# Splitting a chunk's columns in four separate steps instead of one

## The chip, the cores and the metric

The kernel runs on one core of a Trainium2 chip. The metric is the device time of one execution in microseconds (us). Before the change the median of three runs is 905.37 us (904.7 to 907.11).

## The reference

Three blocks follow one another. (1) Causal attention over 4 batches, 8 heads, 576 tokens of 64 features, mixed by a gate with a memory term: `out = g * phi(q) M / (phi(q) z) + (1 - g) * softmax(q k^T / 8) v`. Its output, 2304 tokens by 512 features, is `x`. (2) A feed-forward block `x = (h * sigmoid(h)) @ w_out` with `h = x @ w_in`, 512 to 2048 to 512. (3) A second one, 512 to 1024 to 512, whose middle is `h * softmax(h)`, then a layer norm and a scale.

## The kernel before

All products are done in float32 precision by splitting each operand in a high part (rounded to the format `fp32r`) and a low part (the rest), and adding three products: high by high, high by low, low by high. So each operand of a product has to be split first: one copy on ACT (ScalarE) makes the high part, one subtraction on DVE (VectorE) or POOL (GpSimd) the low part.

Attention goes by pairs of heads, 16 pairs, each of 9 tiles of 64 queries. The program is written out as a list of steps `s`, 9 per pair (`STEPS`). In step `s` each engine does its share of that step in a fixed order: PE (TensorE) does up to two units of transposes of the probabilities (`turn`), then, from step `FIRST` = 44 on, one unit of the feed-forward block (`mlp`), then the scores of one tile, and in four of nine steps a product with the values. ACT does the exponentials (`exp_tile`), the high parts of the transposed probabilities (`unit_hi`), and other splits; DVE does the row maxima (`row_max`), the reciprocals (`sums`), the low parts (`unit_lo`), and the addition that writes a pair's result to `x_t` (`add_half`, four per pair, each raising `x_done` by one). POOL scales the probabilities (`normalise`) and does low parts of queries, values and weights. Engines wait for each other only by semaphores; within one engine the order is as written.

`x_t` holds `x` with features in the partitions: pair `p` writes feature block `p % 4` (128 features, one of `KC` = 4) of batch `p // 4`. Feed-forward units work on chunks of `CH` = 512 tokens. Chunk `c` (0, 1, 2) needs pairs `4c` to `4c + 3`, one per feature block, and starts at the steps `CHUNK_STARTS` = 44, 80 and 116. Its columns are split by `xc_high(c, k)` on ACT (lines 725 to 729) and `xc_low(c, k)` on DVE (930 to 932), one call for each feature block `k`, into `xc_hi` and `xc_lo`. In the kernel before, all four calls stand at the end of the step ahead of the chunk's start (steps 43, 79 and 115): lines 766 to 768 and 794 to 796 on ACT, 1015 to 1017 and 1046 to 1048 on DVE. `xc_high` waits for all 16 additions of the four pairs, and from chunk 1 on for the last unit of the chunk before that reads `xc_hi` (unit H15, which PE does seven steps ahead of the next chunk's start). The last addition of pair `4c + 3` stands in that same step 43, 79 or 115, ahead of the calls; those of the other three pairs are 9, 18 and 27 steps older.

On PE the chunk's first unit (`hidden`, line 1245) does 12 matmuls of 512 columns, three for each `k`, and waits for `xc_split` at `k`'s first: so the matmuls of block 0 need only the first `xc_low`, those of block 3 the fourth. Ahead of it in the same step stand the units of transposes "5" and "phi" (line 1193). A unit of transposes `u` may start when the low part of unit `u - 2` is done (the two banks alternate). After attention a fourth chunk of 768 tokens and the second block follow; they are written apart and not touched.

Of the kernel before, what the change touches and what calls it, by code (L numbers as in the profile page):

```python
# [19 lines left out]
KC = DM // P  # L20
# [7 lines left out]
STEPS = 9  # L28
# [20 lines left out]
ALONE = 4  # L49
# [25 lines left out]
FIRST = STEPS * ALONE + 8  # L75
IDLE = [13, 23, 30, 31]
CHUNK_STARTS = [FIRST + STEPS * ALONE * c for c in range(NC)]


def woven(s):  # L80


    if s < FIRST:
        return None
    c, i = divmod(s - FIRST, STEPS * ALONE)
    if c >= NC or i in IDLE:
        return None
    return c, i - sum(x < i for x in IDLE)
# [14 lines left out]
def tiles_at(step_of, s):  # L103


    return [(n // STEPS, 8 - n % STEPS) for n in range(max(s - 6, 0), min(s, STEPS * NP)) if step_of(n) == s]
# [58 lines left out]
def units_of(s):  # L165


    p, k = divmod(s, STEPS)
    both = [(p, u) if u >= 0 else (p - 1, NU + u) for u in TURN[k]] if k < STEPS else []
    return [(q, u) for q, u in both if 0 <= q < NP]  # L170


def values_of(s):


    p, k = divmod(s, STEPS)
    return (p - 1, VALUES[k]) if k in VALUES and 1 <= p <= NP else None
# [8 lines left out]
def attention_moe_moe2_kernel(nc, q_t, k_t, q_n, v_main, v_tail, m_prev, z_prev, beta,  # L186
                              w1_in, w1_out, w2_in, w2_out, g_ln, out):
    with ExitStack() as ctx:
# [119 lines left out]
        def sem(name):  # L308
            return ctx.enter_context(nc.semaphore(name))
# [11 lines left out]
        pv_done, half_done, x_done = sem("pv_done"), sem("half_done"), sem("x_done")  # L321
# [25 lines left out]
        def h_index(c, j):  # L347
            return NF1 * c + j
# [23 lines left out]
        def y_place(m, at, n):  # L372
            return x_t[:, m * TOK + at:m * TOK + at + n]
# [275 lines left out]
        def _(act):  # L649
# [20 lines left out]
            def half_up(p, i):  # L670
                act.wait_ge(pv_done, 4 * p + i + 1)
                h, lo, hi = i % 2, *((256, S) if i < 2 else (0, 256))
                src, dst = (slice(D, P), slice(0, D)) if h == 0 else (slice(0, D), slice(D, P))
                act.activation(x_half[dst, lo:hi], bank[VALUE_BANKS[h]][src, 0:hi - lo], ACT.Copy).then_inc(half_done, 1)
# [48 lines left out]
                    .then_inc(y_first, 1)  # L723

            def xc_high(c, k):
                act.wait_ge(x_done, 4 * ALONE * (c + 1))
                if c:
                    act.wait_ge(h_done, NF1 * c)
                act.activation(xc_hi[:, k], y_place(k, c * CH, CH), ACT.Copy).then_inc(xc_hi_done, 1)
# [12 lines left out]
            for s in range(FIRST):  # L742
                turns, w = units_of(s), woven(s - 1)
                for q, t in tiles_at(exp_step, s):
                    exp_tile(q, t)
                if values_of(s - 1):
                    half_up(*values_of(s - 1))
                if w and MLP[w[1]][0] == "H":
                    tanh(h_index(w[0], MLP[w[1]][1]))
                elif w and MLP[w[1]][1] == 0:  # L750
                    first_y(w[0], MLP[w[1]][2])
                if w and MLP[w[1]][0] == "H":
                    g_high(h_index(w[0], MLP[w[1]][1]))
                if turns:
                    unit_hi(*turns[0])
                if turns[1:]:
                    unit_hi(*turns[1])
                if first_pass(s) is not None:
                    w_high(first_pass(s))
                if pair_at(s, 1, 1):  # L760
                    q_high(pair_at(s, 1, 1))
                if pair_at(s, 7) is not None:
                    v_high(pair_at(s, 7))
                if pair_at(s, 5, 1):
                    phi_e(pair_at(s, 5, 1))
                if s + 1 in CHUNK_STARTS:
                    for i in range(KC):
                        xc_high((s + 1 - FIRST) // (STEPS * ALONE), i)

            for s in range(FIRST, LASTSTEP):  # L770
                turns, w = units_of(s), woven(s - 1)
                if w and MLP[w[1]][0] == "H":
                    tanh(h_index(w[0], MLP[w[1]][1]))
                elif w and MLP[w[1]][1] == 0:
                    first_y(w[0], MLP[w[1]][2])
                if turns:
                    unit_hi(*turns[0])
                for q, t in tiles_at(exp_step, s):
                    exp_tile(q, t)
                if w and MLP[w[1]][0] == "H":  # L780
                    g_high(h_index(w[0], MLP[w[1]][1]))
                if values_of(s - 1):
                    half_up(*values_of(s - 1))
                if turns[1:]:
                    unit_hi(*turns[1])
                if first_pass(s) is not None:
                    w_high(first_pass(s))
                if pair_at(s, 1, 1):
                    q_high(pair_at(s, 1, 1))
                if pair_at(s, 7) is not None:  # L790
                    v_high(pair_at(s, 7))
                if pair_at(s, 5, 1):
                    phi_e(pair_at(s, 5, 1))
                if s + 1 in CHUNK_STARTS:
                    for i in range(KC):
                        xc_high((s + 1 - FIRST) // (STEPS * ALONE), i)

            for half in range(2):
                for i in range(KC):
# [64 lines left out]
        def _(dve):  # L864
# [65 lines left out]
            def xc_low(c, k):  # L930
                dve.wait_ge(xc_hi_done, KC * c + k + 1)
                dve.tensor_tensor(xc_lo[:, k], y_place(k, c * CH, CH), xc_hi[:, k].bitcast(F32), ALU.subtract).then_inc(xc_split, 1)  # L932
# [55 lines left out]
            for s in range(FIRST):  # L988
                turns, w = units_of(s), woven(s - 1)
                if w and MLP[w[1]][0] == "H":  # L990
                    silu(h_index(w[0], MLP[w[1]][1]))
                elif w and MLP[w[1]][1]:
                    add_y(w[0], *MLP[w[1]][1:])
                if tile_of(s - 1):
                    row_max(*tile_of(s - 1))
                for q, t in tiles_at(sum_step, s):
                    if t != 1:
                        sums(q, GROUP_OF[t] - 1)
                if turns:
                    unit_lo(*turns[0])  # L1000
                if turns[1:]:
                    unit_lo(*turns[1])
                if values_of(s - 1):
                    add_half(*values_of(s - 1))
                if pair_at(s, 1) is not None:
                    phi_two(pair_at(s, 1))
                if pair_at(s, 2, 1):
                    k_high(pair_at(s, 2, 1))
                if pair_at(s, 5, 1):
                    k_low(pair_at(s, 5, 1))  # L1010
                if pair_at(s, 5, 1):
                    phi_one(pair_at(s, 5, 1))
                if first_pass(s) is not None and MLP[first_pass(s)][0] == "B":
                    w_low(first_pass(s))
                if s + 1 in CHUNK_STARTS:
                    for i in range(KC):
                        xc_low((s + 1 - FIRST) // (STEPS * ALONE), i)

            for s in range(FIRST, LASTSTEP):
                turns, w = units_of(s), woven(s - 1)  # L1020
                if tile_of(s - 1):
                    row_max(*tile_of(s - 1))
                if w and MLP[w[1]][0] == "H":
                    silu(h_index(w[0], MLP[w[1]][1]))
                elif w and MLP[w[1]][1]:
                    add_y(w[0], *MLP[w[1]][1:])
                for q, t in tiles_at(sum_step, s):
                    if t != 1:
                        sums(q, GROUP_OF[t] - 1)
                if turns:  # L1030
                    unit_lo(*turns[0])
                if values_of(s - 1):
                    add_half(*values_of(s - 1))
                if turns[1:]:
                    unit_lo(*turns[1])
                if pair_at(s, 1) is not None:
                    phi_two(pair_at(s, 1))
                if pair_at(s, 2, 1):
                    k_high(pair_at(s, 2, 1))
                if pair_at(s, 5, 1):  # L1040
                    k_low(pair_at(s, 5, 1))
                if pair_at(s, 5, 1):
                    phi_one(pair_at(s, 5, 1))
                if first_pass(s) is not None and MLP[first_pass(s)][0] == "B":
                    w_low(first_pass(s))
                if s + 1 in CHUNK_STARTS:
                    for i in range(KC):
                        xc_low((s + 1 - FIRST) // (STEPS * ALONE), i)

            for half in range(2):  # L1050
                for i in range(KC):
# [382 lines left out]
```

## Time and profile before

| | us |
|---|---|
| median of three runs | 905.37 |
| the profiled execution, its own time | 907.41 |
| its span, first to last instruction | 905.6 |
| PE busy | 858.3 (95%) |
| DVE busy | 548.7 (61%) |
| ACT busy | 422.5 (47%) |
| POOL busy | 356.8 (39%) |

A busy time is the sum over an engine's instructions. "idle before" is time in which an engine had nothing running just ahead of an instruction, with the instruction of another engine that ended it. The chain of waits follows the work that ended last back from the end; the granted clock is a share of TensorE's 2.4 GHz.

### The profile page before, as it was taken

How to read it: one execution, taken by the hardware profiler on the slowest of the kernel's cores; microseconds unless marked ns; L12 is line 12 of the kernel's file. 1: busy time of each engine (PE TensorE's matmuls, PEld its weight loads, DVE VectorE, ACT ScalarE, POOL GpSimd, SP SyncE). 2: the span in 40 equal slices, each digit the busy share in tenths (PEclk: the TensorE clock that was granted, in tenths of full speed). 3: DMA queues.
4: the chain of work that ended last, by engine and by line, in shares of the span. 5: the costliest groups of instructions: out<-in, count | busy, mean ns of one | idle time of the engine just before them, and what ended most of it. 6: DMA issues, size and time to landing. Idle time of an engine off the chain costs nothing.

```text
span 905.6 us, 13741 instructions
## 1 busy us (share of the span) xinstructions
PE 858.3 (95%) x4736; PEld 749.9 (83%) x4736; DVE 548.7 (61%) x1216; ACT 422.5 (47%) x928; POOL 356.8 (39%) x367
## 2 busy tenths in 40 slices
PE   4788799999999999999999999999998999999996
PEld 3777688888888888888888879999997888888885
DVE  6888775887775566575565533144425666666663
ACT  4777657766655645556655434334111222222221
POOL 5777657767645446455555224133110000000000
PEclk9888889999999999999999999999998999999999
DMA  5222245666655444544444337434300000000000
GB/s 167 76 66 72 85 145 200 212 207 234 230 182 170 164 140 145 175 141 147 146 150 147 109 130 304 137 117 139 118 0 1 24 23 23 23 23 23 23 24 23
DMA packets 48042, 105.64 MB, mean 117 GB/s; under 512 B 7536, under 2 KB 18800, under 8 KB 47728
## 3 DMA queue, kind: packets, MB, share of 16 engines
q1 hardware_dynamic: 47984, 104.89, 34.6%
q8 instruction: 33, 0.54, 0.2%
q14 instruction: 25, 0.20, 0.1%
HBM read 83.37 MB, written 21.50 MB: 116 GB/s over the span
## 4 chain that ended last, share of the span: by engine, by line
PE 64%; issue 25%; DVE 5%; ACT 2%; POOL 1%; DMA 1%; SPq 1%; POOLq 0%; ACTq 0%
PE banks L1245 23%; PE banks L1257 20%; PE banks L1213 9%; PE banks L1165 7%; PE banks L1193 5%; DVE pt_lo L914 1%; DVE phi L881 1%; PE banks L1371 1%; DVE neg_max L901 1%; POOL st L645 1%; DVE xc_lo L932 1%; PE banks L1168 1%; DMA z_row<-in_z_prev 1%; ACT pt_hi L667 0%; DVE k_lo L876 0%
## 5 line engine op out<-in xcount | busy, mean ns | idle before, releaser
L1257 PE MATMUL banks<-g_hi,wr 128*128 128x512 f32 (+1 forms) x640 | 196.7, 375 | 1.1 <-POOL g_lo L546 0.8
L1245 PE MATMUL banks<-xc_hi,wr 128*128 128x512 f32 x384 | 133.7, 409 | 4.1 <-DVE xc_lo L932 4.1
L1257 PEld LDWEIGHTS banks<-g_hi,wr 128*128 128x128 f32 x640 | 118.6, 188 | 15.7 <-issue 1.6
L524 POOL TENSOR_SCALAR prob<-prob,inv_sum,gate_all 128x576 f32<-128x576 f32 (+2 forms) x144 | 97.8, 681 | 70.5 <-DVE inv_sum L908 68.1
L667 ACT ACTIVATE pt_hi<-banks 128x512 fp32r<-128x512 f32 (+2 forms) x160 | 77.7, 490 | 94.2 <-PE banks L1193 93.0
L1257 PE MATMUL banks<-g_lo,wr 128*128 128x512 f32 (+1 forms) x320 | 117.8, 368 | 0.0
L901 DVE TENSOR_REDUCE neg_max<-banks 128x1 f32<-128x576 f32 (+2 forms) x144 | 69.7, 484 | 66.7 <-PE banks L1168 66.0
L542 POOL TENSOR_TENSOR g_lo<-gu,g_hi 128x512 fp32r<-128x512 f32 x48 | 62.0, 1291 | 111.6 <-ACT g_hi L711 111.5
L914 DVE TENSOR_TENSOR pt_lo<-banks,pt_hi 128x512 fp32r<-128x512 f32 (+2 forms) x160 | 86.9, 547 | 17.0 <-ACT pt_hi L667 16.3
L645 POOL TENSOR_TENSOR st<-st 128x1 f32<-128x1 f32 x18 | 9.9, 549 | 218.5 <-DVE st L1096 218.5
L1213 PE MATMUL banks<-pt_hi,vm 128*128 128x320 f32 (+4 forms) x352 | 92.0, 292 | 2.0 <-issue 1.2
L661 ACT ACTIVATE prob<-banks,neg_max 128x576 f32<-128x576 f32 (+2 forms) x144 | 75.6, 525 | 38.9 <-DVE neg_max L901 37.8
L1245 PEld LDWEIGHTS banks<-xc_hi,wr 128*128 128x128 f32 x384 | 73.4, 191 | 20.2 <-issue 4.9
L1213 PE MATMUL banks<-pt_lo,vm 128*128 128x320 f32 (+4 forms) x352 | 85.2, 288 | 0.0
L1193 PE MATMUL banks<-ident,prob 128*128 128x128 f32 x400 | 69.9, 293 | 11.8 <-DVE pt_lo L914 11.6
L1245 PE MATMUL banks<-xc_lo,wr 128*128 128x512 f32 x192 | 75.8, 395 | 0.0
L546 POOL TENSOR_TENSOR g_lo<-gu,g_hi 128x384 fp32r<-128x384 f32 x32 | 34.7, 1086 | 99.2 <-ACT g_hi L713 99.2
L1213 PEld LDWEIGHTS banks<-pt_hi,vm 128*128 128x128 f32 x352 | 68.4, 194 | 2.7 <-issue 1.9
L1165 PE MATMUL banks<-k_hi,qd_hi 128*128 128x288 f32 (+8 forms) x160 | 54.5, 340 | 16.6 <-POOL qd_lo L504 10.4
L1213 PEld LDWEIGHTS banks<-pt_lo,vm 128*128 128x128 f32 x352 | 68.0, 193 | 0.1
L1245 PE MATMUL banks<-x_hi,wr 128*128 128x384 f32 x256 | 65.7, 334 | 1.3 <-DVE x_lo L937 1.3
L1257 PEld LDWEIGHTS banks<-g_lo,wr 128*128 128x128 f32 x320 | 60.3, 188 | 6.3
(110 smaller groups left out, 1910.9 us busy)
## 6 DMA issues: line engine op xcount, KB each, us to landing
wr<-split_w SPq DMA_DIRECT2D x96, 512.0 KB, 3.3
split_w<-wr SPq DMA_DIRECT2D x32, 512.0 KB, 4.4
q_raw<-in_q_t SPq DMA_DIRECT2D x16, 288.0 KB, 2.8
k_raw<-in_k_t SPq DMA_DIRECT2D x16, 288.0 KB, 3.2
qn_raw<-in_q_n SPq DMA_DIRECT2D x16, 288.0 KB, 3.5
out<-o SPq DMA_DIRECT2D x18, 256.0 KB, 2.0
vm_raw<-in_v_main SPq DMA_DIRECT2D x16, 256.0 KB, 2.6
wr_raw<-in_w_in SPq DMA_DIRECT2D x16, 256.0 KB, 4.3
```

The costliest lines, as they stand in the source:

```text
L524: pool.tensor_scalar(pr, pr, inv_sum[p % 2][:, t:t + 1], gate_all[:, source(p), 1:2], ALU.mult, ALU.mult)\
L542: pool.tensor_tensor(g_lo[:, n % NG], gu[:, n % 2], g_hi[:, n % NG].bitcast(F32), ALU.subtract)\
L546: pool.tensor_tensor(g3_lo[:, i], gu[:, n % 2, 0:CHL], g3_hi[:, i].bitcast(F32), ALU.subtract)\
L661: act.activation(pr, sc, ACT.Exp, bias=neg_max[p % 2][:, t:t + 1], scale=1.0, accum_out=row_sum[p % 2][:, t:t + 1]).then_inc(exp_done, 1)
L667: act.activation(dst, bank[turn_bank(p, u)][:, 0:n * P].rearrange("p (j c) -> p j c", c=P), ACT.Copy)\
L901: dve.tensor_reduce(neg_max[p % 2][:, t:t + 1], sc, axis, ALU.max, negate=True).then_inc(max_done, 1)
L914: dve.tensor_tensor(dst, bank[turn_bank(p, u)][:, 0:n * P].rearrange("p (j c) -> p j c", c=P), hi.bitcast(F32), ALU.subtract).then_inc(pt_ ...
L1165: mm = pe.matmul(b[:, 0:hi - lo], q[i][:, t], k[i][:, lo:hi], start=(n == 0), stop=(n == 2 and hi < w), skip_group_check=True)
L1193: mm = pe.transpose(b[:, i * P:(i + 1) * P], a, ident[:])
L1213: mm = pe.matmul(dst, vm[:, j, h].rearrange("p s d -> p (s d)"), pt[:, block:block + n, c], start=(j == 0 and pt is pt_hi), stop=(j == 6 a ...
L1245: mm = pe.matmul(out_bank, w[:, a, k], x[:, k], start=(i == 0), stop=(i == 3 * KC - 1))
L1257: mm = pe.matmul(out_bank, w[:, a, k], g, start=(i == 0), stop=(i == 11))
```

## The change

Each of the four calls for a chunk goes to a step of its own: block `k` of the chunk that starts at step `S` is split at the end of step `S - 4 + k`, so in steps 40, 41, 42, 43 for chunk 0, 76 to 79 for chunk 1, and 112 to 115 for chunk 2. The place within the step, at its end, is the same. `xc_high(c, k)` now waits for the 4 additions of pair `4c + k` and of all pairs before it, not for those of pair `4c + 3`. Number, size and engine of all instructions are as before.

```diff
             def xc_high(c, k):
-                act.wait_ge(x_done, 4 * ALONE * (c + 1))
+                act.wait_ge(x_done, 4 * (ALONE * c + k + 1))
                 if c:
                     act.wait_ge(h_done, NF1 * c)
                 act.activation(xc_hi[:, k], y_place(k, c * CH, CH), ACT.Copy).then_inc(xc_hi_done, 1)
...
-                if s + 1 in CHUNK_STARTS:
-                    for i in range(KC):
-                        xc_high((s + 1 - FIRST) // (STEPS * ALONE), i)
+                for k in range(KC):
+                    if s + KC - k in CHUNK_STARTS:
+                        xc_high((s + KC - k - FIRST) // (STEPS * ALONE), k)
...
-                if s + 1 in CHUNK_STARTS:
-                    for i in range(KC):
-                        xc_low((s + 1 - FIRST) // (STEPS * ALONE), i)
+                for k in range(KC):
+                    if s + KC - k in CHUNK_STARTS:
+                        xc_low((s + KC - k - FIRST) // (STEPS * ALONE), k)
```

The second and the third edit stand twice each, in the loop over the steps up to 43 and in the loop from 44 on.

## Rows read from the trace of the kernel before

**Rows 1.** The page, part 1: busy time, share of the span, instructions.

```profile
PE 858.3 (95%) x4736; PEld 749.9 (83%) x4736; DVE 548.7 (61%) x1216; ACT 422.5 (47%) x928; POOL 356.8 (39%) x367
```

**Rows 2.** Waits of PE, 119 to 545 us: total us, times, longest.

```profile
PE banks L1245 <- DVE xc_lo L932: 2.1, 2, 1.0
```

**Rows 3.** Waits of PE, 60 to 119 us.

```profile
PE banks L1193 <- DVE pt_lo L914: 6.5, 5, 1.9
...
PE banks L1245 <- DVE xc_lo L932: 2.0, 1, 2.0
```

**Rows 4.** Windows: us, busy time (count) of each engine, PE clock, DMA share, GB/s.

```profile
99.00:113.40 14.40, 8.42 (x58) 6.66 (x58) 12.38 (x30) 11.86 (x28) 13.15 (x14) 0.86 0.32 113
113.40:119.60 6.20, 6.17 (x17) 4.55 (x17) 4.22 (x6) 1.80 (x5) 2.29 (x2) 0.50 0.01 5
...
245.00:261.00 16.00, 14.96 (x94) 12.98 (x92) 11.47 (x27) 9.75 (x23) 9.26 (x9) 1.00 0.68 231
```

**Rows 5.** Timeline of PE before chunk 0: start, us, instruction, idle before it.

```profile
106.83 0.63 PE L1193 MATMUL banks<-ident,prob 128*128 128x128 f32 x4 [0.37 <-DVE pt_lo L914]
...
109.70 0.87 PE L1193 MATMUL banks<-ident,prob 128*128 128x128 f32 x3 [1.92 <-DVE pt_lo L914]
110.37 1.06 PE L1193 MATMUL banks<-ident,phi 128*128 128x128 f32 x4
113.43 0.77 PE L1245 MATMUL banks<-xc_hi,wr 128*128 128x512 f32 x1 [2.00 <-DVE xc_lo L932]
```

**Rows 6.** Timeline of PE at chunk 1.

```profile
259.33 0.60 PE L1193 MATMUL banks<-ident,phi 128*128 128x128 f32 x4
260.97 0.47 PE L1245 MATMUL banks<-xc_hi,wr 128*128 128x512 f32 x1 [1.04 <-DVE xc_lo L932]
```

**Rows 7.** The chain of waits, 88 to 125 us: start, us, what.

```profile
101.99 0.40 DVE neg_max L901
...
103.31 1.79 DVE k_lo L876
105.10 0.67 DVE phi L881
...
113.43 5.79 PE banks L1245 x12
```

**Rows 8.** The chain of waits, 240 to 270 us.

```profile
260.97 2.99 PE banks L1245 x12
```

**Rows 9.** Lines 729, 932 and 876: duration in ns min/median/max, first and last start.

```profile
L729 ACT ACTIVATE xc_hi<-x_t x12: 612/619/632, 110.7 to 404.5; 128x512 fp32r<-128x512 f32 x12
...
L932 DVE TENSOR_TENSOR xc_lo<-x_t,xc_hi x12: 676/678/1969, 111.3 to 406.5; 128x512 fp32r<-128x512 f32 x12
...
L876 DVE SCALAR_TENSOR_TENSOR k_lo<-k_raw,k_hi x16: 746/750/1873, 4.9 to 468.9; 128x576 fp32r<-128x576 f32 x16
```

**Rows 10.** Timeline of DVE: the first `xc_lo` of chunks 0 and 1.

```profile
111.31 1.97 DVE L932 TENSOR_TENSOR xc_lo<-x_t,xc_hi 128x512 fp32r<-128x512 f32 x1 [0.70 <-ACT xc_hi L729]
...
259.06 1.76 DVE L932 TENSOR_TENSOR xc_lo<-x_t,xc_hi 128x512 fp32r<-128x512 f32 x1 [0.26 <-ACT xc_hi L729]
```

**Rows 11.** Timeline of POOL before chunks 0 and 1.

```profile
101.55 1.27 POOL L537 TENSOR_TENSOR wr<-wr_raw,wr 128x512 fp32r<-128x512 f32 x1 [0.51 <-ACT wr L699]
103.08 1.40 POOL L504 TENSOR_TENSOR qd_lo<-q_raw,qd_hi 64x576 fp32r<-64x576 f32 x1 [0.26 <-POOL wr L537]
...
111.33 1.40 POOL L512 TENSOR_TENSOR qn_raw<-phi,z_row 128x576 f32<-128x576 f32 x1
...
258.98 1.29 POOL L530 TENSOR_TENSOR vm<-vm_raw,vm 128x512 fp32r<-128x512 f32 x1
```

**Rows 12.** Timeline of DVE in steps 76 to 79: three of its idle places.

```profile
246.56 0.15 DVE L906 TENSOR_SCALAR inv_sum<-row_sum 128x1 f32<-128x1 f32 x1 [0.74 <-ACT prob L661]
...
254.26 0.36 DVE L901 TENSOR_REDUCE neg_max<-banks 128x1 f32<-128x192 f32 x1 [1.25 <-PE banks L1168]
...
256.68 0.15 DVE L906 TENSOR_SCALAR inv_sum<-row_sum 128x1 f32<-128x1 f32 x1 [1.47 <-ACT prob L661]
```

More of the change, by code:

```diff
@@ L793, in _ @@
                     phi_e(pair_at(s, 5, 1))
-                if s + 1 in CHUNK_STARTS:
-                    for i in range(KC):
-                        xc_high((s + 1 - FIRST) // (STEPS * ALONE), i)
+                for k in range(KC):
+                    if s + KC - k in CHUNK_STARTS:
+                        xc_high((s + KC - k - FIRST) // (STEPS * ALONE), k)
             for half in range(2):
@@ L1014, in _ @@
                     w_low(first_pass(s))
-                if s + 1 in CHUNK_STARTS:
-                    for i in range(KC):
-                        xc_low((s + 1 - FIRST) // (STEPS * ALONE), i)
+                for k in range(KC):
+                    if s + KC - k in CHUNK_STARTS:
+                        xc_low((s + KC - k - FIRST) // (STEPS * ALONE), k)
             for s in range(FIRST, LASTSTEP):
@@ L1045, in _ @@
                     w_low(first_pass(s))
-                if s + 1 in CHUNK_STARTS:
-                    for i in range(KC):
-                        xc_low((s + 1 - FIRST) // (STEPS * ALONE), i)
+                for k in range(KC):
+                    if s + KC - k in CHUNK_STARTS:
+                        xc_low((s + KC - k - FIRST) // (STEPS * ALONE), k)
             for half in range(2):
```

## The prediction

> **What bounds the kernel now.** I read the busy shares first. PE is busy 858.3 of 905.6 us [rows 1], so a change that leaves PE's work alone can only win PE's idle time, some 47 us, or time that PE spends at the lower clock. Then the waits of PE. Between 119 and 545 us, a stretch with two chunk starts in it, PE waits for `xc_lo` twice, 2.1 us in all, 1.0 at most [rows 2]. Between 60 and 119 us it waits for it once more, 2.0 us, but there it also waits 6.5 us in five places for `pt_lo`, the low parts of the transposes [rows 3]. So the three chunk starts hold 2.0 + 2.1 = 4.1 us of wait for the moved work, and they are of two kinds.
>
> The windows tell the kinds apart. Ahead of chunk 1 (245 to 261 us) PE is busy 14.96 of 16 us at clock 1.00, DVE 11.47 and ACT 9.75: PE is the bound and the others have gaps [rows 4]. Ahead of chunk 0 (99 to 113.4 us) PE is busy 8.42 of 14.4 us and DVE 12.38, ACT 11.86, POOL 13.15: DVE and its partners are the bound, PE follows them [rows 4]. The chain of waits says the same: there it runs on DVE from one instruction to the next (`neg_max` 101.99, `k_lo` 103.31, `phi` 105.10) [rows 7]. Behind chunk 0's start (113.4 to 119.6 us) the granted clock is 0.50, which is 1.2 GHz, after PE had stood still 1.92 and 2.00 us in short order [rows 4, 5]; the first unit's 12 matmuls take 5.79 us there [rows 7] against 2.99 at chunk 1 at the full clock [rows 8].
>
> **Chunks 1 and 2.** Removed: the wait of 1.04 us [rows 6], twice, 2.1 us in all [rows 2]. PE's first matmul needs only block 0's `xc_lo`, which will be done four steps early. What is late next? The fourth `xc_lo` alone stays in step 79. Its place on DVE is 259.06, where block 0's stood, and it then ends by 259.06 + 1.76 = 260.82 [rows 10]. PE comes to block 3 after nine of twelve matmuls: it starts at 260.97 - 1.04 = 259.93 and is there at 259.93 + 9/12 x 2.99 = 262.2 [rows 6, 8]. Margin 1.4 us, so that wait does not come back.
>
> Added in steps 76 to 78: three copies on ACT and three subtractions on DVE, at 0.62 and 0.68 us each [rows 9], 1.9 and 2.0 us. They delay what stands behind them on their engines: the row maximum of the next step first, thus the exponentials on ACT, and the low parts that PE's transposes ask for. DVE's idle places in these steps are 0.74, 1.25 and 1.47 us, 3.5 in all [rows 12], of which the last lies in step 79 behind all three: 2.0 fits in, and 3 x 1.97 = 5.9 us, the longest `xc_lo` seen [rows 9], would not. I take them as hidden, since PE shows no wait for DVE's or ACT's attention work in 119 to 545 us, and so has slack to each. No DMA is issued by the moved calls; SP's queue waits for none of them until the fourth chunk. POOL waits for `inv_sum`, up to a microsecond later than now, with PE not waiting for it. Term: -2.1 us (bounds: -2.1, and 0 if a new wait eats it).
>
> **Chunk 0.** Removed: the wait of 2.00 us [rows 5]. Added: three subtractions on DVE in steps 40, 41 and 42, in the very chain that sets when PE may do its transposes. Their bodies are 3 x 0.68 = 2.0 us [rows 9]. To that comes a collision. The first `xc_lo` took 1.97 us at 111.31, with POOL's subtraction over two SBUF tensors from 111.33 to 112.73 beside it, where others take 0.68 [rows 9, 10, 11]; chunk 1's took 1.76 beside POOL's at 258.98 to 260.27 [rows 10, 11]. So DVE gets through when POOL's instruction ends: 112.73 + 0.68 = 113.4, 260.27 + 0.68 = 260.95, both within 0.15 us of what was measured.
>
> The Trainium skill (SBUF — State Buffer, section "SBUF: two separate sides") has this as a rule: DVE with two SBUF inputs and a GpSimd instruction share a port pair under an exclusive lock, and the loser "fully blocks". By that rule an early `xc_lo` pays for whatever POOL has just begun. The trace agrees with 1.97 against 0.68 [rows 9].
>
> Block 0's copy would run on ACT at about 101.4 and be there at 102.0; POOL's `wr` stands from 101.55 to 102.82 [rows 11], so DVE waits 0.8 us and ends at 103.5. `k_lo`, in the next step, had 1.87 us beside POOL's `qd_lo` of 103.08 to 104.48, against 0.75 free [rows 9, 11]: 1.1 us of blocking. Moved back by 1.5 us it meets the end of that and the next POOL instruction; I estimate 0.7 us of blocking there, 0.4 less. Delay of the chain: 2.0 + 0.8 - 0.4 = 2.4 us. PE's transposes "5" wait for that chain (1.92 us before 109.70 for `pt_lo` [rows 5]), so they start at 112.1, the "phi" transposes behind them, and PE is at the feed-forward unit 2.4 us later than now: it is there at 113.43 - 2.00 = 111.43 now and at 113.8 then, and waits no more. So the wait of 2.00 is exchanged for 2.4 of lateness: +0.4 us.
>
> The clock gives some back. PE's unbroken run begins at 113.43 now and brings the clock up by 119.6; it would begin with the transposes at 112.1, 1.3 us earlier. If the clock rises as much earlier, 1.3 us at half speed are done at full speed, 0.6 us saved. Term for chunk 0: +0.4 - 0.6 = -0.2 us. Bounds: the wait goes, nothing is late and the clock never falls, -2.00 - (5.79 - 2.99) = -4.8 us; or each early `xc_lo` costs the longest row, 3 x 1.97 - 2.00 = +3.9 us. I take the value worked out from the rows of steps 40 and 41, -0.2, near the middle of these ends.
>
> **Sum.** -2.1 - 0.2 = -2.3 us. The profiled execution took 907.41 us around a span of 905.6, so its span would be 903.3. Its time is 2.0 us above the median of the runs shown, 905.37; the difference carried to that median gives 903.1 us. The change is 0.25%. About 0.3% (2.7 us) is what a measurement of this kernel can tell from no change, so the likeliest outcome lies just inside of it.
>
> **The rivals.**
>
> *The whole wait goes.* If the steps 40 to 42 have room, all 4.1 us go: 901.3 us, and down to 898.5 (905.37 - 2.1 - 4.8) if the clock stays up. For it: the 0.70 us of DVE idle ahead of `xc_lo` [rows 10] and ACT's 2.5 idle us in that window [rows 4]. Against it: the unbroken DVE pieces in the chain [rows 7] and only 2.0 idle us in 14.4 on DVE.
>
> *Nothing is gained.* The added work in steps 76 to 78 meets POOL as at chunk 0 and pushes a row maximum or `pt_lo` past PE's slack, so that a new wait of about 1 us on a transpose or a score takes the place of the 1.04: 905.4 us, or 905.2 with chunk 0's term. Against it: 3.5 us of idle places for 2.0 of work [rows 12].
>
> *Slower: the port.* Each early `xc_lo` of chunk 0 starts just behind a POOL instruction and takes 1.97 us. The chain ahead of PE's transposes is then 5.9 us late, 3.9 net of the wait, less 2.1 at the other chunks: +1.8 us, 907.2. It decides from a chain 4.1 us late, or 1.4 us for each `xc_lo`. For it: POOL is busy 13.15 of 14.4 us in this window [rows 4]. Against it: a subtraction that starts while DVE holds the port waits on POOL's side, and a later DVE chain may as well miss POOL. A longer PE idle time ahead of the transposes (1.92 now) would also keep the clock low for longer.
>
> **How the numbers follow.** My forecast 0.55, the whole wait 0.20, nothing gained 0.14, the port 0.11. Faster by over 0.3% is below 902.65: nearly all of the first rival, 0.19, and 0.4 of my forecast's own spread (901.9 to 904.6, from chunk 0's clock and blocking), 0.22: 0.41. Slower by over 0.3% is above 908.1: part of the last rival, with the runs' own scatter (904.7 to 907.11) 0.06. Same: 0.53. The range of 8 in 10 leaves out the far ends of the first and the last rival: 900.6 to 905.8.
>
> **What would show it.** Right: in the waits of PE no `xc_lo` row above 0.1 us; at chunks 1 and 2 PE's "phi" transposes are followed at once by the feed-forward unit; in steps 40 to 42 the chain still runs on DVE, and the idle time ahead of PE's transposes "6" and "5" (0.37 and 1.92 us now [rows 5]) grows by some 2 us together; some early `xc_lo` above 1.2 us with a POOL instruction beside it. The rise of the clock behind chunk 0 comes up to 1.3 us earlier than 119.6. Wrong: the idle time ahead of these transposes does not grow, so DVE had room there; or PE shows waits in 245 to 261 us for `pt_lo` or `prob`; or the clock in 113.4 to 119.6 is 1.00, which would be worth up to 2.8 us more than I count; or the loss at chunk 0 reaches 4 us.

## The result and the profile after

| | before | after |
|---|---|---|
| median | 906.59 us (14 runs, 903.35 to 909.32) | 902.72 us (14 runs, 898.7 to 905.0) |
| profiled execution | 907.41 us, span 905.6 | 900.24 us, span 898.4 |

The ratio is 0.9956, 95% interval [0.994, 0.9973]: some 4.0 us faster (2.4 to 5.4). The forecast was 2.3 us faster with a change inside 0.3% as the likeliest class; the time lies in the forecast's range, and the gain is about 1.7 times the forecast. That 902.72 stands so near to the forecast's 903.1 is in part luck: the forecast started from a median of three runs, 905.37, and the median of 14 runs of the same kernel is 1.2 us higher. The scatter of each kernel is several us wide, so a difference of two single executions (here 7.2 us) says little. Below, times are therefore taken from a landmark of the same profile: PE's scores of step 40, which stand ahead of everything that the change moves. They start at 100.73 us before and at 98.52 after; these 2.2 us are not the change's.

Waits of PE from 119 to 545 us, after (columns as in [rows 2]). The row for `xc_lo` is gone [rows 2], and no other took its place:

```profile
PE banks L1245 <- DVE x_lo L937: 1.3, 1, 1.3
PE banks L1257 <- POOL g_lo L542: 0.3, 1, 0.3
```

Waits of PE from 60 to 119 us, after. `xc_lo` is gone here too, and the wait for `pt_lo` has not grown but shrunk, from 6.5 to 5.3 us [rows 3]:

```profile
PE banks L1165 <- ACT prob L661: 5.4, 4, 2.7
PE banks L1193 <- DVE pt_lo L914: 5.3, 4, 1.7
```

Timeline of PE at chunk 1, after: the "phi" transposes, then the feed-forward unit at once.

```profile
254.88 0.60 PE L1193 MATMUL banks<-ident,phi 128*128 128x128 f32 x4
255.24 0.47 PE L1245 MATMUL banks<-xc_hi,wr 128*128 128x512 f32 x1
```

From start to start this is 0.36 us, where it was 260.97 - 259.33 = 1.64 [rows 6]. Chunk 1 wins 1.28 us, and chunk 2 shows the same two numbers. The idle time read before was 1.04: a wait is counted from the modelled end of the transposes, and the next matmul can start while they still drain.

Timeline of PE before chunk 0, after. The reader is to compare distances from step 40's scores with those of before:

```profile
98.52 0.41 PE L1165 MATMUL banks<-k_hi,qd_hi 128*128 128x320 f32 x1 [1.07 <-ACT prob L661]
...
109.50 0.87 PE L1193 MATMUL banks<-ident,prob 128*128 128x128 f32 x3 [1.17 <-DVE pt_lo L914]
110.17 1.06 PE L1193 MATMUL banks<-ident,phi 128*128 128x128 f32 x4
110.88 0.78 PE L1245 MATMUL banks<-xc_hi,wr 128*128 128x512 f32 x1
```

The transposes "5" come 10.98 us behind the scores (109.50 - 98.52); they came 8.97 behind (109.70 [rows 5] less 100.73). So the way to them has grown by 2.0 us. The feed-forward unit comes 12.36 us behind, against 12.70: of the wait of 2.00 us only 0.3 is left as gain. The chain of waits shows where the 2.0 us went:

```profile
99.81 1.35 DVE xc_lo L932
...
102.41 0.66 DVE k_lo L876
103.07 0.67 DVE phi L881
103.74 0.60 DVE xc_lo L932
...
105.58 1.22 DVE xc_lo L932
...
111.23 3.77 PE banks L1245 x12
```

All three early subtractions are links of the chain, 3.2 us in all, and `k_lo` has become 1.13 us shorter (1.79 [rows 7]), since POOL's `qd_lo` (the row at 100.87 below) is all but done when `k_lo` starts at 102.4. The last row is the second half of the story: chunk 0's first unit takes 3.77 us in the chain instead of 5.79 [rows 7]. Windows of the kernel after (columns as in [rows 4]) show where the granted clock was at its lower level:

```profile
102.00:104.00 2.00, 1.04 (x6) 0.76 (x6) 2.00 (x4) 1.95 (x7) 1.90 (x2) 0.76 0.00 0
104.00:106.00 2.00, 2.00 (x11) 2.00 (x11) 1.97 (x7) 1.45 (x4) 1.92 (x2) 0.50 0.00 0
...
112.00:114.00 2.00, 2.00 (x8) 1.58 (x7) 1.97 (x3) 0.30 (x2) 0.80 (x1) 0.68 0.04 16
114.00:116.00 2.00, 2.00 (x13) 1.69 (x12) 1.33 (x4) 2.00 (x7) 0.76 (x1) 1.00 0.00 0
```

It fell at about 103.0 (a mean of 0.76 over two microseconds) and rose at about 113.3, in the middle of the first unit. Windows of the kernel before:

```profile
108.00:110.00 2.00, 0.29 (x2) 0.33 (x3) 1.30 (x3) 1.98 (x4) 2.00 (x3) 0.85 0.61 166
...
118.00:120.00 2.00, 2.00 (x9) 1.66 (x9) 0.38 (x3) 0.60 (x1) 1.28 (x1) 0.59 0.00 0
```

The same reading gives a fall at 109.4 and a rise at 119.6, behind that unit. So the low stretch is 10.2 us long in both profiles, and counted from step 40's scores it begins and ends some 4.1 us earlier after the change. It begins at 4.5 us, and PE's idle time ahead of the transposes "5" is shorter for that (1.17 us against 1.92): at the lower clock PE needs longer for the work before them.

Not all of the unit's shorter time is the clock's. From the unit's first matmul to the scores behind it the kernel before takes 5.59 us (113.43 to 119.02) and the changed one 3.96 (110.88 to 114.84), which is 1.6 us less. In the kernel before POOL held up the second subtraction of chunk 0 too, and two of the unit's matmuls take 1.19 us from start to start (114.42 to 115.61) where two others at the same clock take 0.85 (116.04 to 116.89). So some 0.3 of the 1.6 us is a wait inside the unit. Timelines of POOL and DVE, kernel before:

```profile
112.69 1.72 POOL L530 TENSOR_TENSOR vm<-vm_raw,vm 128x512 fp32r<-128x512 f32 x1
```

```profile
113.21 1.75 DVE L932 TENSOR_TENSOR xc_lo<-x_t,xc_hi 128x512 fp32r<-128x512 f32 x1
```

POOL pays as well. In the changed kernel its scaling of the probabilities, started at 102.55, waits while DVE does `k_lo`, `phi` and `xc_lo` in a row:

```profile
100.87 1.58 POOL L504 TENSOR_TENSOR qd_lo<-q_raw,qd_hi 64x576 fp32r<-64x576 f32 x1 [0.26 <-POOL wr L537]
102.55 2.22 POOL L524 TENSOR_SCALAR prob<-prob,inv_sum,gate_all 128x448 f32<-128x448 f32 x1
```

The Trainium skill (SBUF — State Buffer, "SBUF: two separate sides") says of the shared port pair that whoever starts first holds it for the whole instruction and the other blocks; the trace shows it in both directions, 1.35 us for a subtraction of 0.68 and 2.22 for a scaling that takes 0.72 at the same size elsewhere.

At the end of the first unit (scores of step 44) the changed kernel stands 16.32 us behind step 40's scores and the kernel before 18.29. So this profile has 2.0 us from chunk 0, 2 x 1.28 = 2.6 from chunks 1 and 2, and 0.5 from stretches that are not the change's, beside the 2.2 ahead of step 40.

### The profile page after: what moved, and what is told of

It is laid out like the page before. It is cut to its first block, busy times and chain, and to the rows that moved or that the text cites. A ratio compares the mean times of both kernels' runs of the same rounds, so it can differ in the third digit from the quotient of the medians.

```text
span 898.4 us, 13741 instructions
## 1 busy us (share of the span) xinstructions
PE 854.5 (95%) x4736; PEld 747.8 (83%) x4736; DVE 547.8 (61%) x1216; ACT 422.4 (47%) x928; POOL 359.5 (40%) x367
## 4 chain that ended last, share of the span: by engine, by line
PE 65%; issue 25%; DVE 4%; ACT 2%; POOL 1%; DMA 1%; SPq 1%; POOLq 0%; ACTq 0%
PE banks L1245 22%; PE banks L1257 20%; PE banks L1213 9%; PE banks L1165 6%; PE banks L1193 6%; DVE pt_lo L914 1%; PE banks L1371 1%; DVE phi L881 1%; DVE neg_max L901 1%; POOL st L645 1%; DMA z_row<-in_z_prev 1%; PE banks L1168 1%; ACT pt_hi L667 0%; DVE xc_lo L932 0%; DMA k_raw<-in_k_t 0%
## 5 line engine op out<-in xcount | busy, mean ns | idle before, releaser
L524 POOL TENSOR_SCALAR prob<-prob,inv_sum,gate_all 128x576 f32<-128x576 f32 (+2 forms) x144 | 100.6, 701 | 67.2 <-DVE inv_sum L908 64.8
L1165 PE MATMUL banks<-k_hi,qd_hi 128*128 128x288 f32 (+8 forms) x160 | 54.1, 338 | 17.0 <-POOL qd_lo L504 10.2
```

The source lines that it names most:

```text
L524: pool.tensor_scalar(pr, pr, inv_sum[p % 2][:, t:t + 1], gate_all[:, source(p), 1:2], ALU.mult, ALU.mult)\
L1165: mm = pe.matmul(b[:, 0:hi - lo], q[i][:, t], k[i][:, lo:hi], start=(n == 0), stop=(n == 2 and hi < w), skip_group_check=True)
```

## The experiments

All were timed in five rounds beside the kernel before. Distances are from step 40's scores.

| | median us | ratio to before, interval | transposes "5" | first unit | its end | clock, 20 us |
|---|---|---|---|---|---|---|
| before | 907.3, 906.85, 907.17, 906.22 | | 8.97 | 12.70 | 18.29 | 0.74 |
| E0 changed kernel | 902.15 | 0.9936 [0.9913, 0.9958] | 10.99 | 12.37 | 16.31 | 0.74 |
| E1 chunk 0 only | 905.23 | 0.9972 [0.9953, 0.999] | 11.00 | 12.38 | 17.02 | 0.83 |
| E2 chunks 1, 2, looser wait | 900.87 | 0.9918 [0.9896, 0.994] | 8.99 | 10.86 | 14.31 | 0.91 |
| E3 step 38 | 899.53 | 0.9905 [0.9886, 0.9925] | 8.98 | 9.90 | 13.43 | 1.00 |
| E4 wait only | 903.96 | 0.9963 [0.9944, 0.9983] | 8.97 | 10.84 | 15.24 | 0.91 |
| E5 doubled, chunk 0 | 905.63 | 0.9987 [0.9972, 1.0003] | 14.90 | 16.28 | 19.97 | 0.66 |
| E6 doubled, chunks 1, 2 | 905.27 | 0.9974 [0.9952, 0.9996] | 11.00 | 12.38 | 16.36 | 0.74 |
| E7 chunks 1, 2, old wait | 902.59 | 0.9941 [0.9919, 0.9962] | 9.00 | 12.74 | 18.34 | 0.74 |
| E8 before, POOL waits | 905.1 | 0.997 [0.9952, 0.9989] | 8.98 | 11.42 | 16.23 | 0.83 |
| E9 step 38, POOL waits | 899.66 | 0.9908 [0.9883, 0.9932] | 8.99 | 9.91 | 12.73 | 1.00 |
| E10 step 38 again | 899.08 | 0.9904 [0.988, 0.9928] | 8.99 | 9.91 | 13.46 | 1.00 |
| E11 = E7 again | 904.53 | 0.9977 [0.996, 0.9995] | 8.99 | 12.74 | 18.25 | 0.83 |

The four medians of before belong to E0 to E3, E4 to E6, E7 to E10, and E11. The first two distances agree within 0.05 us between kernels that have the same code there. The third does not, since it depends on where the low stretch lies: E0 and E1 have 16.31 and 17.02, E2 and E4 14.31 and 15.24. Nor do the medians; I put that down to the clock elsewhere in the kernel, which no run isolates. The last column is the mean granted clock in the 20 us that begin with step 40's scores.

**E0, the changed kernel again.**

> The changed kernel once more, beside the others of this group. Both theories: 0.994 to 0.997 of the kernel before, some -4 us. Profile: the chain on DVE from step 40's scores to the transposes "5" again 2.0 us longer than before, PE's first feed-forward unit of chunk 0 right behind the transposes. If the clock's share at chunk 0 is chance, its first unit may take anything from 3.0 to 5.8 us (3.8 in the first profile).

As expected: both distances are those of the first profile, and the end of the first unit too (16.31 and 16.32).

**E1, chunk 0 alone.** The step in which a block is split comes from a small function:

```diff
+def split_at(c, k):
+    return CHUNK_STARTS[c] - (KC - k if c == 0 else 1)
...
-                for k in range(KC):
-                    if s + KC - k in CHUNK_STARTS:
-                        xc_high((s + KC - k - FIRST) // (STEPS * ALONE), k)
+                for c in range(NC):
+                    for k in range(KC):
+                        if s == split_at(c, k):
+                            xc_high(c, k)
```

> Only chunk 0's columns are split in steps 40 to 43; chunks 1 and 2 as before in one step. Theory A (the wait of 2.0 us at chunk 0 is exchanged for 2.0 us on DVE's chain, and what is won there is the clock): -0.3 us and a clock share of 0 to -2, together -0.5 to -2.3 us. Theory B (chunk 0's wait is won whole and DVE had room): -2 us and more, and no longer chain. Waits of 1.04 us for xc_lo stay at chunks 1 and 2.

The gain is 2.5 us (0.9 to 4.3). The chain is 2.0 us longer (11.00), as theory A has it; the unit starts 0.3 us earlier and ends 1.3 earlier. Here the clock fell only 9.4 us behind the scores instead of 4.5, and the chain is as long as in E0. So PE's slower clock cost nothing ahead of the transposes, and with PE at the full clock their idle time does grow, from 1.92 to 3.16 us. Timeline of PE in E1:

```profile
111.62 0.88 PE L1201 MATMUL banks<-ident,prob 128*128 128x128 f32 x3 [3.16 <-DVE pt_lo L920]
```

The gaps at chunks 1 and 2 are still 1.65 and 1.64 us.

**E2, chunks 1 and 2 alone.** The same, with `KC - k if c else 1`.

> Only chunks 1 and 2 are split early; chunk 0 as before in one step. Theory A: each start wins the distance from the phi transposes to the first feed-forward matmul, 1.64 - 0.36 = 1.28 us, so -2.6 us in all (ratio 0.997). Theory B (only the 1.04 us of idle time is won, the rest of the gain is chunk 0's): -2.1 us. Theory C (the chunks share nothing): E1 and E2 add up to the whole change.

The gaps are 0.35 and 0.36 us, but the kernel is 7.4 us faster than before (5.4 to 9.4). Its median is lower than the whole change's (E0), though the two intervals overlap, and its gain is far above the 2.6 us expected. None of the theories had that. Its chunk 0 was not as before: the copies stood in step 43, but each waited only for its own pair, and chunk 0's first unit started 10.86 us behind the scores instead of 12.70. That asked for the two apart, E4 and E7.

**E4, the wait only.** All splits in step 43, 79 and 115 (`split_at` gives `CHUNK_STARTS[c] - 1`), with the looser wait.

> All four splits of a chunk stay in one step as before; only the wait of each copy on ACT is for its own pair. Theory A (the place in the order makes the gain, not the wait): at chunks 1 and 2 nothing, since ACT comes to the copies when the last addition is done anyway; at chunk 0 ACT's idle time of 0.49 us ahead of the first copy goes, and then -0.5 us if the first subtraction is not held by POOL, 0 if it is. In all 0 to -0.5 us. Theory B (the looser wait makes the gain): about -4 us.

Both theories missed. Chunks 1 and 2 have their old gaps of 1.64 us, so there the wait is worth nothing. At chunk 0 it wins 1.86 us of start and 3.05 at the unit's end (3.98 in E2, with the same code there), more than the moves do (1.98 in E0, 1.27 in E1). The timelines of DVE and POOL show why:

```profile
107.24 0.43 DVE L927 TENSOR_TENSOR x_t<-banks,x_half 64x256 f32<-64x256 f32 x1
107.77 2.67 DVE L938 TENSOR_TENSOR xc_lo<-x_t,xc_hi 128x512 fp32r<-128x512 f32 x4
```

```profile
106.80 3.09 POOL L528 TENSOR_SCALAR prob<-prob,inv_sum,gate_all 128x320 f32<-128x320 f32 x3
109.86 1.85 POOL L516 TENSOR_TENSOR qn_raw<-phi,z_row 128x576 f32<-128x576 f32 x1
```

DVE starts `xc_lo` 0.5 us behind the start of its last addition (107.77 against 107.24), where it was 1.1 us before, and gets the port ahead of POOL's last scaling and its product for phi. The four subtractions take 2.67 us, where the first alone took 1.97 [rows 10], and now it is POOL that stands still; PE shows no wait for it. My expectation had only the 0.49 us of ACT's idle time, not what 0.6 us decides at the port.

**E7 and E11, chunks 1 and 2 with chunk 0 wholly as before.** As E2, with

```diff
-                act.wait_ge(x_done, 4 * (ALONE * c + k + 1))
+                act.wait_ge(x_done, 4 * (ALONE * c + k + 1) if c else 4 * ALONE)
```

> Only chunks 1 and 2 are split early, and chunk 0 is wholly as before, its copies waiting for all 16 additions too (in E2 they had the looser wait). Theory A (each of these starts wins 1.28 us, the distance between the phi transposes and the first feed-forward matmul going from 1.64 to 0.36): -2.6 us, ratio 0.997, chunk 0 as before with PE's first unit 12.7 us behind step 40's scores. Theory B (E2's gain beyond that came from somewhere else than chunk 0's wait): the gain stays near E2's.

> E7 once more (chunks 1 and 2 early, chunk 0 wholly as before): its profile accounts for -2.6 us, its six timed runs lay 4.6 us under the kernel before. Theory A (the rest is the scatter of the clock ahead of chunk 0 and behind the fourth chunk, in code that is the same): -1 to -4 us here, the two gaps again 0.35 us. Theory B (the early splits win something more that the profile's landmarks miss): again -4.5 us or more.

Both have chunk 0's distances of before (12.74 and 12.74) and gaps of 0.35 or 0.36 us, 2.6 us of gain in the profile. The medians gave 4.6 and 1.7 us below before, ratios 0.9941 and 0.9977, whose intervals just meet. The first alone would have spoken against 2.6 us; the two together do not. I take the profile's 2.6 as the size, and the difference between the two as scatter; no run shows what the scatter is made of.

**E5 and E6, the early subtractions twice.**

```diff
+                if k < KC - 1 and c == 0:
+                    dve.tensor_tensor(xc_lo[:, k], y_place(k, c * CH, CH), xc_hi[:, k].bitcast(F32), ALU.subtract).then_inc(twice, 1)
+                    dve.wait_ge(twice, 0 + k + 1)
                 dve.tensor_tensor(xc_lo[:, k], y_place(k, c * CH, CH), xc_hi[:, k].bitcast(F32), ALU.subtract).then_inc(xc_split, 1)
```

In E6 the condition is `c > 0` and the wait is for `3 * (c - 1) + k + 1`.

> The changed kernel with each early subtraction of chunk 0 (steps 40 to 42) done twice on DVE, same operands. Theory A (they stand in the chain): +2.0 us for the bodies, up to +4 with POOL in the way, against the changed kernel. Theory B (DVE has room): 0.

> The changed kernel with each early subtraction of chunks 1 and 2 done twice on DVE. Theory A (PE is the bound and DVE has slack, 1.45 us left idle in steps 76 to 79): 0, or up to +0.3 us. Theory B (DVE is already late for PE there): +0.7 us or more for each doubled one that is not covered, up to +4.

E5: the transposes come 14.90 us behind the scores, 3.9 later than in the changed kernel, for 3 x 0.68 = 2.0 us of added work. So the steps 40 to 42 have no room at all. With POOL beside them the price is double: the three repeats take 1.79, 0.88 and 0.99 us in the chain, and `k_lo` 1.44 instead of 0.66. In time, 905.63 us is 0.9987 of before, and the interval reaches 1.0003: the loss at chunk 0 (1.7 us at the unit's end) takes back most of what chunks 1 and 2 win.

E6: theory A missed, for the repeats are not wholly covered. Waits of PE from 119 to 545 us in E6:

```profile
PE banks L1197 <- DVE pt_lo L915: 1.0, 2, 0.5
```

A second set of 2.0 us per chunk brings a new wait of 0.5 us on the transposes "phi" each time. From one to the next landmark that is 0.67 us at chunk 1 (140.71 us from step 44's scores to chunk 1's transposes against 140.04 after the change). So of the 2.0 us some 1.3 were covered: that much of DVE's slack the change itself had left. Its median is 3.1 us above E0's, of another group; the profile accounts for 1.4 of them, and the rest stays open.

**E8, POOL held back in the kernel before.** To show the port by itself:

```diff
+                if s == FIRST:
+                    pool.wait_ge(xc_split, KC)
                 if pair_at(s, -1):
                     phi_times_z(pair_at(s, -1))
```

> The kernel before with one wait added: POOL does its product for phi and its low part of the values in step 44 only when chunk 0's four subtractions are done, so that no POOL instruction over SBUF stands beside the first of them. Theory A (the first subtraction's 1.97 us are 0.68 of work and 1.3 of being held by POOL): all four take 0.68 us, PE's wait for xc_lo shrinks from 2.00 to about 0.7 us and chunk 0's first unit starts 1.3 us earlier, 11.4 us behind step 40's scores; -1.3 us. Theory B (1.97 us comes from something else, a wait for the copy or for PSUM): no difference.

Timeline of DVE and waits of PE (60 to 125 us) in E8:

```profile
113.73 2.50 DVE L934 TENSOR_TENSOR xc_lo<-x_t,xc_hi 128x512 fp32r<-128x512 f32 x4 [0.70 <-ACT xc_hi L731]
```

```profile
PE banks L1247 <- DVE xc_lo L934: 0.7, 1, 0.7
```

Theory A in every number: four in 2.50 us instead of 4.85, PE's wait 0.7 instead of 2.0 us [rows 3], the unit 11.42 us behind the scores as forecast. So 1.3 of chunk 0's 2.00 us of wait came from POOL's product for phi, which nobody was waiting for. The time is 0.997 of before, 2.7 us less (1.0 to 4.4); the expected 1.3 lies inside.

**E3, E9 and E10, a better place.** While PE does its products with the values in step 38, DVE stands idle 3.27 us and ACT 4.48 us. Timelines of DVE and ACT, kernel before:

```profile
96.78 0.76 DVE L914 TENSOR_TENSOR pt_lo<-banks,pt_hi 128x256 fp32r<-128x256 f32 x2 [3.27 <-ACT pt_hi L667]
```

```profile
95.91 0.43 ACT L674 ACTIVATE x_half<-banks 64x320 f32<-64x320 f32 x1 [4.48 <-PE banks L1213]
```

Blocks 0 to 2 of chunk 0 have been ready since step 34 and fit in there. The four places of the change get the condition `and (s >= FIRST - 1)`, so that only block 3 is left to them at chunk 0:

```diff
                 for q, t in tiles_at(exp_step, s):
                     exp_tile(q, t)
+                if s == FIRST - 6:
+                    for k in range(KC - 1):
+                        xc_high(0, k)
                 if values_of(s - 1):
                     half_up(*values_of(s - 1))
...
                         sums(q, GROUP_OF[t] - 1)
+                if s == FIRST - 6:
+                    for k in range(KC - 1):
+                        xc_low(0, k)
                 if turns:
                     unit_lo(*turns[0])
```

> The changed kernel, but blocks 0 to 2 of chunk 0 are split in step 38, ahead of ACT's copies to x_half and DVE's low parts there, where the trace of before has DVE idle 3.27 us and ACT 4.48 us while PE does its products with the values. Theory A (in steps 40 to 42 the three subtractions lengthen the chain by 2.0 us): a further -2.0 us against the changed kernel, -6 us against before (ratio 0.9935), the chain from step 40's scores to the transposes "5" back at 9.0 us. Theory B (DVE had room in steps 40 to 42): no difference to the changed kernel.

> The version with step 38 once more, beside the others of this group, since it had 5 timed runs only. Again the chain from step 40's scores to the transposes "5" 9.0 us, the first unit 9.9 us behind the scores; -5 to -7 us against before, ratio 0.992 to 0.9945.

Timelines of DVE and PE in E3:

```profile
95.05 1.88 DVE L935 TENSOR_TENSOR xc_lo<-x_t,xc_hi 128x512 fp32r<-128x512 f32 x3
97.80 0.76 DVE L917 TENSOR_TENSOR pt_lo<-banks,pt_hi 128x256 fp32r<-128x256 f32 x2 [0.87 <-ACT pt_hi L667]
```

```profile
110.71 0.52 PE L1199 MATMUL banks<-ident,prob 128*128 128x128 f32 x3 [1.93 <-DVE pt_lo L917]
...
111.63 0.48 PE L1251 MATMUL banks<-xc_hi,wr 128*128 128x512 f32 x1
...
114.36 0.50 PE L1251 MATMUL banks<-xc_hi,wr 128*128 128x512 f32 x1 [0.44 <-DVE xc_lo L935]
```

The three take 1.88 us and 0.87 of idle time is left behind them. The chain is back at 8.98 us and the unit starts at 9.90. The clock in the 20 us from step 40's scores is 1.00 in all three profiles of this version, where every version whose unit starts later has 0.66 to 0.91. E3 and E10 are 0.9905 and 0.9904 of before, 8 us faster, and 2.6 us below E0, which ran in E3's group: the fastest version found. The expected further 2.0 us came, with 0.6 more, though the intervals of the two overlap; the profiles have 2.9 us at the first unit's end (13.43 against 16.31).

> The version with blocks 0 to 2 of chunk 0 split in step 38 and chunks 1 and 2 as in the change, with the same wait for POOL in step 44. Theory A: block 3's subtraction takes 0.68 instead of 1.99 us, PE's last wait of 0.44 us ahead of block 3's matmuls goes; -0.4 us against the version without the wait. Theory B (POOL's later start costs as much again on phi or the values): 0 or slower.

E9's profile has the wait of 0.44 us gone and the unit's end 0.7 us earlier (12.73), but no time that can be told from E10's (899.66 and 899.08).

## Why the prediction was right, and where it was off

- **Chunks 1 and 2.** Right, and the size a little low: 2.1 us forecast, 2 x 1.28 = 2.6 in the profile. The term was read as idle time [rows 2, 6]; the distance between the two starts would have given 1.28. That the fourth subtraction would end in time held: it took 1.76 us again, and PE did not wait. That steps 76 to 78 would take the added work without a wait of PE's held too, and by E6 about 1.3 us of DVE's time was left there.
- **Chunk 0, the chain.** Right: 2.4 us of delay forecast, 2.0 in the profile (10.98 against 8.97), 3.9 more when the work is doubled (E5). The parts were less right than their sum: 1.35 us for the first `xc_lo`, against 0.8 + 0.68 = 1.5 forecast; 1.22 for the third, where I had counted no collision; and 1.1 less on `k_lo` where I had counted 0.4 less. Two errors cancelled. The wait of 2.00 us was exchanged for lateness, as forecast; net 0.3 us won instead of 0.4 lost.
- **Chunk 0, the clock.** This is the term that was mis-sized. I took 0.6 us, for a rise 1.3 us earlier. The rise came near 113.3 us, 14.8 behind step 40's scores, against 18.9 before, and the unit took 1.6 us less, some 1.3 of it by the clock and 0.3 by the wait inside it, which I had not seen. The step behind the number failed: I let the rise follow the start of PE's unbroken run. But the rise came 3.8 us behind that start (109.50) after the change and 6.2 behind it (113.43) before, and the whole low stretch had moved, its fall included. What set the moment of the fall stays open; E1 has it 4.9 us later with the same code there. The mean clock over the 20 us is 0.74 in both kernels; what differs is what PE did while it was low. Before, the low stretch lay on the whole first feed-forward unit [rows 4]; after, 6.5 of its 10.2 us lay ahead of the transposes "5", where DVE and not PE set the pace. That it can differ is shown by E1: the same code there, and the unit ended 0.7 us later than in E0 (17.02 against 16.31). So the larger part of the 1.6 us is one placement of the low stretch among several; how large the term is on average, no run shows.
- **The signs.** Two of those that I had named for "wrong" came to the letter. The idle time ahead of the transposes "6" and "5" did not grow: it is 0 and 1.17 us (0.37 and 1.92 before), because PE ran at the lower clock there; the distance from the scores and E1's 3.16 us show that the chain did grow. And the clock is at 1.00 in 113.4 to 119.6, because the whole kernel runs earlier there; 2.4 us of the unit lie ahead of the rise. Both signs were read at fixed times or on idle time, and neither can tell what the distance from a landmark tells.
- **The whole.** -2.1 - 0.2 was forecast; the profile has -2.6 - 2.0, the medians -4.0. So chunk 0's term was ten times too small, and the forecast of the time held because its range was wide enough. The class "faster by over 0.3%", which had 0.41, came; it was not the likeliest.
- **The rivals.** "The whole wait goes" was forecast at 901.3 us, a gain of 4.1, which is nearer to the measured 4.0 than my 2.3, but for the wrong reason: the chain did grow. "Nothing is gained" and "the port" did not come; an early subtraction took 1.35 us at most, not 1.97, and those of chunks 1 and 2 0.68 or 0.69 each.
- **What the prediction did not see.** The edit has two parts, and for chunk 0 the looser wait alone is worth at least as much as the whole edit there (E4: 0.9963, E1: 0.9972, intervals overlapping; 3.05 and 1.27 us at the unit's end), because it lets DVE reach the port ahead of POOL. I had read the 1.97 us [rows 10] as a price of moving the work, and not as one that could be taken off where it stood.

## What to carry to other kernels

Work that is ready early should go to a step where the engine that does it is idle, not merely to an earlier step: the same three subtractions cost the chain 2.0 us in steps 40 to 42 and nothing in step 38. Before work is moved off the critical place, look at what stretches it there: two thirds of chunk 0's wait was a neighbour's instruction that nobody needed yet. And compare profiles from a landmark ahead of the change, since two executions of the same code may stand 5 us apart there.

## What was not expected of the hardware

- A DVE subtraction of two SBUF tensors and a POOL instruction over SBUF tensors held each other up in both directions, and half a microsecond decided who paid: `xc_lo` 1.97 us or 0.68, POOL's scaling 2.22 or 0.72. DVE instructions back to back kept POOL out for all of them in E4 and at 102.55 after the change, but not in the kernel before, where POOL's `vm` came in between the first and the second subtraction.
- With PE's first unit starting 9.9 us behind step 40's scores the granted clock stayed at 2.4 GHz through chunk 0's start in three profiles of three; with 10.8 us or more it fell in each of the other eleven. When it fell differs between profiles of the same code.
- An idle time ahead of a matmul that follows transposes reads 0.24 us shorter than what its removal gives (1.04 against 1.28, twice), and 2.00 against 2.35 at the lower clock.
